# SyncE's attention loads ahead of weights, a unit's tables in three parts, other score steps

**Profiler page.** The page is one execution under the profiler, slowest core; times in us unless marked ns, Lnnn a source line. Parts: engine busy times, 40 slices in busy tenths (PEclk is TensorE's granted clock), DMA queues, the critical chain, the costliest instruction groups (busy, mean ns, idle before and its releaser), DMA issues.

```text
span 1379.4 us, 26618 instructions
## 1 busy us (share of the span) xinstructions
PE 1336.7 (97%) x10589; PEld 1133.8 (82%) x10589; DVE 860.3 (62%) x1698; ACT 569.0 (41%) x1063; POOL 279.3 (20%) x270
## 2 busy tenths in 40 slices
PE   5889699999999999999999999999999999999999
PEld 5778587898888898888898888889888889888888
DVE  6975564986574784675584756396657478323285
ACT  1434244951414761324573143284141476211175
POOL 4856555001323000413000234000132000000000
PEclk7899899999999999999999999999999999999999
DMA  7498687866665756555655655655655465655552
GB/s 227 107 341 284 196 281 259 305 252 201 203 210 190 244 190 207 193 204 206 240 185 186 212 197 200 232 208 186 212 199 190 161 221 189 221 186 200 181 193 88
DMA packets 104683, 289.23 MB, mean 210 GB/s; under 512 B 9936, under 2 KB 64304, under 8 KB 104560
## 3 DMA queue, kind: packets, MB, share of 16 engines
q1 hardware_dynamic: 104128, 287.22, 60.8%
q10 hardware_dynamic: 432, 0.31, 0.1%
HBM read 242.61 MB, written 42.52 MB: 207 GB/s over the span
## 4 chain that ended last, share of the span: by engine, by line
PE 89%; POOL 4%; DVE 2%; issue 2%; DMA 1%; SPq 1%; ACT 1%; DVEq 0%; POOLq 0%; ACTq 0%
PE bank L816 14%; PE bank L817 13%; PE bank L818 13%; PE bank L847 9%; PE bank L848 9%; PE bank L849 9%; PE bank L874 5%; PE bank L872 5%; PE bank L873 5%; PE bank L710 3%; PE bank L768 1%; POOL TOT L1448 1%; DMA KU<-qka 1%; PE bank L688 1%; POOL RG L1533 1%
## 5 line engine op out<-in xcount | busy, mean ns | idle before, releaser
L1048 ACT ACTIVATE HH<-GG 128x512 fp32r<-128x512 f32 x192 | 121.1, 631 | 616.0 <-PE bank L849 469.7
L816 PE MATMUL bank<-XB,RG 128*128 128x512 f32 x864 | 345.1, 399 | 6.9 <-DVE GG L1293 2.7
L817 PE MATMUL bank<-XB,RG 128*128 128x512 f32 x864 | 339.8, 393 | 0.0
L818 PE MATMUL bank<-XB,RG 128*128 128x512 f32 x864 | 339.8, 393 | 0.0
L1293 DVE SCALAR_TENSOR_TENSOR GG<-bank,PB 128x512 f32<-128x512 f32 x192 | 134.6, 701 | 312.0 <-PE bank L818 311.9
L847 PE MATMUL bank<-HH,RG 128*128 128x512 f32 x576 | 224.8, 390 | 0.0
L848 PE MATMUL bank<-HH,RG 128*128 128x512 f32 x576 | 224.6, 390 | 0.0
L849 PE MATMUL bank<-HL,RG 128*128 128x512 f32 x576 | 224.3, 389 | 0.0
L816 PEld LDWEIGHTS bank<-XB,RG 128*128 128x128 f32 x864 | 162.7, 188 | 44.8 <-issue 7.3
L1498 POOL TENSOR_TENSOR KU<-KU,TOT 128x256 f32<-128x256 f32 x80 | 61.2, 793 | 675.6 <-PE bank L710 675.6
L818 PEld LDWEIGHTS bank<-XB,RG 128*128 128x128 f32 x864 | 162.7, 188 | 35.0
(11 more groups left out here) (121 smaller groups left out, 1680.7 us busy)
## 6 DMA issues: line engine op xcount, KB each, us to landing
RG<-scratch SPq DMA_DIRECT2D x240, 768.0 KB, 4.3
scratch<-RG SPq DMA_DIRECT2D x48, 768.0 KB, 5.2
VS<-vp SPq DMA_DIRECT2D x11, 768.0 KB, 6.2
WS<-w SPq DMA_DIRECT2D x32, 192.0 KB, 3.3
PB<-probs SPq DMA_DIRECT2D x6, 1024.0 KB, 9.2
AU<-qka SPq DMA_DIRECT2D x11, 512.0 KB, 5.6
R<-qka SPq DMA_DIRECT2D x11, 512.0 KB, 5.3
KU<-qka SPq DMA_DIRECT2D x11, 512.0 KB, 6.3
```

The lines of the kernel that those rows point to most:

```text
L816: nc.tensor.matmul(out, w1(g, 0, kt), x_part(m, 0, kt), start=(kt == order[0]), stop=False)
L817: nc.tensor.matmul(out, w1(g, 0, kt), x_part(m, 1, kt), start=False, stop=False)
L818: last = nc.tensor.matmul(out, w1(g, 1, kt), x_part(m, 0, kt), start=False, stop=(kt == order[-1]))
L1048: nc.scalar.activation(HH[:, h_slot(g)], GG[:, h_slot(g)], ACT.Copy).then_inc(high, 1)
```

**Starting point.**

| what | us or share |
|---|---|
| median of 3 runs | 1379.22 (1378.28 to 1380.21) |
| the profiled execution: own time, span | 1381.19, 1379.4 |
| TensorE matmuls busy | 1336.7 (97%) |
| VectorE busy | 860.3 (62%) |
| ScalarE busy | 569.0 (41%) |
| GpSimd busy | 279.3 (20%) |
| mean granted TensorE clock | 0.985 |
| chain that ended last | PE 89%, POOL 4%, DVE 2%, issue 2%, DMA 1%, SPq 1%, ACT 1% |
| HBM over the span | 207 GB/s |

**Task.**

```python
for t in range(S):                                   # attention
    state = alpha[:, :, t, :, None] * state + k_t (outer) v_t
    y[:, :, t] = q_t @ state
p = domain_probs / (domain_probs.sum(-1, keepdims=True) + 1e-09)
for e in range(4):                                   # experts, F = 1024
    h = np.maximum(x @ w1[e], 0.0)
    out += p[:, e:e + 1] * (h @ w2[e])
h = x @ w_in                                         # second network, 2048 wide
g = h - np.tanh(h)
return g @ w_out
```

**Patch.** SyncE does the attention's step of a slot ahead of the slot's staging, saving and refill. GpSimd's `prepare` no longer makes products 1 to 8 of the tables; for the followers of units in the slots they come in two more parts, in the next two steps. Score steps are 2, 5, 7, all steps behind them are one later, a unit begins at slot 4 instead of 5, and the second unit of a block 13 slots after the first instead of 12. So for the first unit only the diagonal (slot 4) and the first score level (slot 6) move, a slot earlier; for the second unit the diagonal (17) and the first level (19) stay and all that follows is one slot later.

```diff
-FIRST_STEP = 5
-STAGGER = 12
-DIAGONAL, SCORES, TURN, DELTAS, STATES, CARRY, ATTEND, X_OUT, MOVE = 0, (2, 4, 6), 8, 9, 10, 11, 12, 13, 14
+FIRST_STEP = 4
+STAGGER = 13
+DIAGONAL, SCORES, TURN, DELTAS, STATES, CARRY, ATTEND, X_OUT, MOVE = 0, (2, 5, 7), 9, 10, 11, 12, 13, 14, 15
@@ SyncE
                     g = m * SLOTS + s
+                    for u, step in units_at(m, s):
+                        attention(u, step)
                     if m == 0 and g + LEAD < SLOTS:
                         if g + LEAD + STAGES < SLOTS:
                             stage(g + LEAD + STAGES)
                         save(g + LEAD)
                     elif SLOTS <= g + LEAD < NTB * SLOTS:
                         refill(g + LEAD)
-                    for u, step in units_at(m, s):
-                        attention(u, step)
@@ GpSimd
                 spread_distant(u)
-                tabulate(u, 1, 9)
...
-                if step == DELTAS and follower(u) is not None:
-                    prepare(follower(u))
+                if follower(u) is not None:
+                    if step == DELTAS:
+                        prepare(follower(u))
+                    if step == STATES:
+                        tabulate(follower(u), 1, 4)
+                    if step == CARRY:
+                        tabulate(follower(u), 4, 9)
...
             prepare(2, carried_at(1))
+            tabulate(2, 1, 9)
```

**Outcome.** Change in run time: -1.1%.

| | us |
|---|---|
| kernel after, median of 4 runs | 1363.33 (1362.75 to 1365.01) |
| kernel before, beside it | 1379.59 (1378.28 to 1380.21) |
| ratio | 0.9886, 95% interval 0.9874 to 0.9898 |
| the profiled execution after: own time, span | 1363.26, 1361.4 |
| mean granted TensorE clock in it | 1.0 (before 0.985) |

The change takes 16.3 us off, 18.0 us between the two profiled spans. The same kernel, measured once more beside the last experiments, gave 1365.76 us beside 1380.59 for the kernel before, a ratio of 0.9895 (0.9877 to 0.9913); the gain is 15 to 16 us. The profiled executions of the two measurements differ by 0.4 us only (spans 1361.4 and 1361.8).

A forecast was written before the change was run, and what follows sets the result against it. The prediction took TensorE, busy for 97% of the span, to bound the kernel. Gains 11.5 + 1.8 + 2.1 + 1 + 1.3 = 17.7 us, less 3 given back: 1379.2 - 14.7 = 1364.5 us, 8 in 10 between 1360 and 1371.

The forecast's parts named there:

- the third term: First block: the wait for the raised keys of level 1 gets a slot more, 1.3 us gained.
- The keys' wait: First block: TensorE's wait for unit 3's keys goes as their load is issued near 132.5 us, 11.5 us gained.
- its slow matmuls: First block, behind the gap for unit 3's keys: matmuls at half clock go, about 1.8 us gained.
- The gap at 215 us: After GpSimd's work for unit 4: the 2.14 us gap should go with the tables in parts, 2.1 us gained.
- half the slow stretch behind it: Behind the gap at 215 us: half the slow stretch goes with that gap, 1 us gained.
- The wait for the raised keys of the second score level: First block: this wait, at level 1, gets a slot more, 1.3 us gained.
- 3 us given back to DMA and GpSimd: Behind the keys' gap: slack it gave DMA and GpSimd is gone, some waits will show, 3 us lost.
- The other side: Four steady blocks: SyncE delays refills about 4 us each, eating the gain, 1382 us; slower was given 0.04.

The follow-up runs named there:

- keys' load alone: The kernel before with only the load of unit 3's keys moved ahead of slot 14's weights in the first block: 1371.66 us, ratio 0.9933.
- all but the parts: The changed kernel with GpSimd's tables in one piece again: 1367.85 us, ratio 0.9918.

**Why the prediction was right.**

The forecast was 1364.5 us, between 1360 and 1371, from 1379.2; measured were 1363.3 and 1365.8 us. The main cause: in the first block the transfer of unit 3's keys was issued at 147.07 us, behind weights whose staging waited for GpSimd, and TensorE, which bounds the kernel, stood 11.5 us for it; the changed kernel issues it at 130.50 us, and the wait is gone. The buffer of the keys had been free since 122.9 us, the end of the last transpose that reads it. Moving this one transfer and nothing else took 8.2 us off (1371.66 against 1379.86 us).

The places and the main mechanism were right; that the number came so close is in part luck. The forecast takes 14.7 us off: 13.3 at the keys, 3.1 behind unit 4's tables, 1.3 at a score level, less 3 given back. Between the two profiled executions it is 10.9 at the keys with all that is given back there, 3.4 behind unit 4's tables and 3.6 up to slot 11, together 17.9 of 18.0 us; of the 3.2 us that the forecast is short of this, 2.3 are in the third term. By medians the gain is 16.3 and 14.8 us.

- **The keys' wait (11.5 us) and its slow matmuls (1.8 us).** Right. Between slots 17 and 29 of the first block the changed kernel is 10.9 us shorter (61.86 instead of 72.78); the 2.4 us that are missing from 13.3 are for the most part two new waits, 1.9 and 0.3 us, at unit 3's first scores. SyncE's new order alone gives 8.35 us of the 10.9: with the table still made in one piece, the split behind it holds TensorE 1.1 us at slot 18, and part of the matmuls behind ran at half clock. The tables in parts, with SyncE's old order, give 3.6 us, since SyncE still issued six transfers ahead of the keys' load.
- **The gap at 215 us (2.1 us) and half the slow stretch behind it (1 us).** Right: slots 29 to 34 take 32.12 instead of 35.49 us, 3.4 us less. The tables in parts do it: 32.1 to 32.2 us in every kernel tried that has them, 34.0 to 35.5 in every one that has not.
- **The wait for the raised keys of the second score level, which gets a slot more (1.3 us).** The mechanism was wrong and the size too small. TensorE did wait 1.3 us there for GpSimd's raised keys, but right behind it stood a longer wait, for VectorE (2.4 us), and matmuls at half clock; neither was in the sum. The wait for GpSimd did not set the time: it was also gone in the kernels with SyncE's order alone and with the tables in parts alone, and slot 9 came no earlier in them (101.38 and 101.97 us, 101.28 before). The new steps bring unit 2's first scores from slot 7 to slot 6, and VectorE gets its twelve picks and the rotation that follows (6.6 us in the kernel before) done earlier: slot 9 comes at 98.8 to 100.0 us in the first five profiles with the first scores at slot 6, and at 101.3 to 102.3 in the six with them at slot 7. That is 2.4 us between the means, and 1.2 to 1.6 us more up to slot 11 where the clock had fallen behind the wait (0.89 from 100 to 115 us). Three later tries, scores at slot 6 too, came between or behind: 101.9 us with the rotation put a slot later, 100.8 with unit 2's tables in parts, 100.7 with both. So the scores' slot alone does not decide. With the first level put back to slot 7 the changed kernel took 1367.51 us.
- **3 us given back to DMA and GpSimd.** The size was right (2.2 us of waits between slots 17 and 29), the place wrong: no wait for DMA came up, with DMA 0.73 to 0.99 busy from 100 to 160 us. VectorE is what the changed kernel meets: it is busy 13.12 of 14 us from 146 to 160.
- **The other side, refills late in the steady blocks.** It did not happen. A steady block takes 219 us before and after, and from slot 34 to the end they take 1132.8 and 1132.7 us.

Here is the stretch that the forecast missed, VectorE in the timeline of the kernel before, from the picks of unit 2's first scores to slot 9's product (start, duration, operation):

```profile
89.04 3.93 DVE L1160 COPY_PREDICATED SC<-masks,bank 128x192 f32<-128x192 int32 x12
92.58 0.91 DVE L1293 SCALAR_TENSOR_TENSOR GG<-bank,PB 128x512 f32<-128x512 f32 x1
93.41 1.40 DVE L1299 TENSOR_TENSOR HL<-GG,HH 128x512 fp32r<-128x512 f32 x1
94.73 1.11 DVE L1202 COPY R<-R 128x256 f32<-128x256 f32 x1
95.76 4.54 DVE L1207 TENSOR_TENSOR R<-R,TOT 128x256 f32<-128x256 f32 x3
100.34 0.69 DVE L389 TENSOR_TENSOR R<-R,TOT 128x512 f32<-128x512 f32 x1
100.95 0.42 DVE L393 TENSOR_TENSOR R<-R,TOT 128x256 f32<-128x256 f32 x1
101.28 0.68 DVE L1293 SCALAR_TENSOR_TENSOR GG<-bank,PB 128x512 f32<-128x512 f32 x1
```

and TensorE's waits there, in the same kernel:

```profile
PE bank L816 <- DVE GG L1293: 2.4, 1, 2.4
PE bank L710 <- POOL KU L1498: 1.3, 1, 1.3
```

No line has idle time ahead of it: VectorE goes from picks to rotation to slot 9's product without a break, so an earlier start is what helps. Putting the rotation itself a slot later in the changed kernel did not help (1367.21 against 1365.76 us): TensorE then waited 3.8 us, and slot 9 came 2.9 us later than with the rotation in its place (101.89 against 99.02).

What stays open: SyncE's order, the tables in parts and the new steps, each alone, give 7.8, 7.5 and 1.9 us, together 17.2 (15 to 16 measured for the whole), and taking each out of the whole costs 7.4, 4.5 and 5.1 us; the changed kernel's own median differed by 2.4 us between two measurements, so how far the parts overlap is read only from the lengths between slots.

**What to carry to other kernels.**

When a bound engine waits for a transfer, follow the wait through the queue that issues it: here the data's buffer had long been free and the issuing engine stood at another transfer's wait, and one load moved ahead of it was worth 8 us. Where a helper engine makes something long between short pieces that others wait for, cut it into parts. Before a wait is put into a sum, check that the chain runs through it: the one for the raised keys here stood in front of a longer wait for another engine. When the gap to be removed is large, look next at the engine that is busy without a break around it; the gain is what this engine leaves.

**What the runs showed of the hardware.**

**VectorE's products of two SBUF tiles are stretched beside GpSimd's splits.** In the changed kernel the 128x512 product at L389 took 2.21 us beside a split of 2.02 us (from 94.81), and 0.69 us in the repetition, where it ran after GpSimd was done. It happens again in the next unit: 2.35 us for L389 and 2.06 us for the 128x256 product at L393 beside two splits from 143.33, against 0.42 us, the median of the 20 times that L393 runs on VectorE in this kernel. Kernel after, VectorE, then GpSimd:

```profile
95.16 2.21 DVE L389 TENSOR_TENSOR R<-R,TOT 128x512 f32<-128x512 f32 x1
...
143.36 2.35 DVE L389 TENSOR_TENSOR R<-R,TOT 128x512 f32<-128x512 f32 x1
145.64 2.06 DVE L393 TENSOR_TENSOR R<-R,TOT 128x256 f32<-128x256 f32 x1
```

```profile
94.81 2.02 POOL L1537 TENSOR_TENSOR RG<-WS,RG 128x768 fp32r<-128x768 f32 x1
...
143.33 4.09 POOL L1537 TENSOR_TENSOR RG<-WS,RG 128x768 fp32r<-128x768 f32 x2
```

The kernel after, again, the same line of VectorE:

```profile
96.87 0.69 DVE L389 TENSOR_TENSOR R<-R,TOT 128x512 f32<-128x512 f32 x1
```

By the Trainium skill's page "GPSIMD Engine Reference" (section Specifications) GpSimd shares its SBUF interfaces with VectorE and contends with VectorE instructions that have two SBUF inputs; this trace agrees, 2.21 against 0.69 us.

**The clock behind a short gap is not the same in each kernel.** Behind the 2.1 to 2.2 us gap near slot 30 the granted clock was 0.96 and 0.95 (before, 200 to 240 us) and 0.91 (keys' load alone; all but the parts), but 1.00 with the order alone and with the steps alone. Slots 29 to 34 took 35.4 to 35.5 us in the first three and 34.0 to 34.1 in the other two: the fall to 1.2 GHz costs 1.4 us when it comes. Why it comes in some of these kernels only is not shown. Behind the 11.5 us gap it came (0.63 from 146 to 160 us, matmuls 0.43 instead of 0.23 us apart).

**Half the clock cost nothing in a stretch of small matmuls.** In the kernel before, the granted clock was 0.53 and 0.50 from 20 to 30 and from 30 to 40 us, in the kernel after 1.00. From 30 to 40 us TensorE was busy 9.67 us in both, with 333 and 339 matmuls of 64x32 (L730) of 291 ns each, and slot 0 came at 65.35 and at 65.88 us. That is one profile of each.
